# Second layer of a two-layer network: a new order of ScalarE and VectorE work, and an intermediate in PSUM

**Trace summary.** How to read it: one execution, slowest core, us unless ns; L and a number is a source line. 1 busy time by engine, 2 the same in 40 slices (tenths; PEclk the granted TensorE clock), 3 DMA queues, 4 the chain that set the end, 5 groups by cost and what they waited for, 6 DMA issues and landing times.

```text
span 969.0 us, 14130 instructions
## 1 busy us (share of the span) xinstructions
PE 916.2 (95%) x5550; PEld 742.3 (77%) x5550; DVE 484.5 (50%) x622; ACT 415.4 (43%) x697; POOL 359.4 (37%) x288
## 2 busy tenths in 40 slices
PE   7699999999999999999999997997997997998996
PEld 6588888888888888888887875885885885886784
DVE  7633223323233222310217767776777676677664
ACT  1253332223223223223556555555555555555453
POOL 6475434433334433432554222222223222223222
PEclk7899999999999999999999998998999999999899
DMA  7545321122112122100332001001001000100000
GB/s 196 147 123 135 90 68 37 36 56 84 37 37 69 44 64 69 28 1 33 115 98 83 1 0 66 1 1 57 10 0 33 34 0 4 62 1 0 33 1 32
DMA packets 17153, 48.13 MB, mean 50 GB/s; under 512 B 2752, under 2 KB 2752, under 8 KB 17088
## 3 DMA queue, kind: packets, MB, share of 16 engines
q1 hardware_dynamic: 17088, 47.23, 16.9%
HBM read 37.79 MB, written 9.44 MB: 49 GB/s over the span
## 4 chain that ended last, share of the span: by engine, by line
PE 57%; DVE 27%; ACT 10%; issue 3%; POOL 1%; DMA 0%; POOLq 0%; ACTq 0%; DVEq 0%
PE bank L378 25%; PE bank L397 24%; DVE shared L615 11%; DVE shared L613 6%; DVE g L621 5%; ACT shared L494 5%; ACT shared L496 5%; PE bank L315 3%; DVE shared L611 3%; PE bank L333 2%; PE bank L340 1%; PE bank L345 1%; PE bank L309 1%; PE bank L353 1%; POOL shared L704 0%
## 5 line engine op out<-in xcount | busy, mean ns | idle before, releaser
L691 POOL TENSOR_TENSOR g_lo<-g,g_hi 128x512 fp32r<-128x512 f32 x192 | 249.0, 1297 | 521.6 <-ACT g_hi L473 521.6
L397 PE MATMUL bank<-g_hi,w_hi 128*128 128x512 f32 x576 | 233.1, 405 | 34.6 <-ACT x_out L467 21.0
L397 PE MATMUL bank<-g_lo,w_hi 128*128 128x512 f32 x576 | 228.3, 396 | 0.0
L397 PE MATMUL bank<-g_hi,w_lo 128*128 128x512 f32 x576 | 228.1, 396 | 0.0
L473 ACT ACTIVATE g_hi<-g 128x512 fp32r<-128x512 f32 x192 | 121.2, 631 | 131.0 <-PE bank L397 105.9
L378 PE MATMUL bank<-x_hi,w_hi 128*128 128x512 f32 x576 | 168.3, 401 | 0.0
L397 PEld LDWEIGHTS bank<-g_hi,w_hi 128*128 128x128 f32 x576 | 109.7, 191 | 72.0 <-ACT g_hi L473 23.4
L378 PE MATMUL bank<-x_hi,w_lo 128*128 128x512 f32 x576 | 164.8, 395 | 0.0
L378 PE MATMUL bank<-x_lo,w_hi 128*128 128x512 f32 x576 | 162.8, 391 | 0.0
L615 DVE SCALAR_TENSOR_TENSOR shared<-shared 128x512 f32<-128x512 f32 x96 | 142.4, 1483 | 3.3
L494 ACT ACTIVATE shared<-shared 128x512 f32<-128x512 f32 x96 | 60.7, 632 | 170.4 <-DVE shared L615 170.4
(11 more groups left out here) (63 smaller groups left out, 584.4 us busy)
## 6 DMA issues: line engine op xcount, KB each, us to landing
w_raw<-w_in SPq DMA_DIRECT2D x32, 384.0 KB, 3.2
shared<-aqk_in SPq DMA_DIRECT2D x44, 192.0 KB, 3.6
v_sb<-v_in SPq DMA_DIRECT2D x24, 256.0 KB, 4.2
shared<-aqk_in SPq DMA_DIRECT2D x48, 96.8 KB, 3.8
mid<-x_out SPq DMA_DIRECT2D x6, 768.0 KB, 3.8
shared<-mid SPq DMA_DIRECT2D x6, 768.0 KB, 5.5
out<-x_out SPq DMA_DIRECT2D x5, 768.0 KB, 4.0
out<-x_out SPq DMA_DIRECT2D x3, 256.0 KB, 2.4
```

The lines of the kernel that those rows point to most:

```text
L397: mm = nc.tensor.matmul(acc[m][:, :], wp[:, f, cols], gp[:, tile % GB, :], start=(f == 0 and n == 0), stop=(f == FT - 1 and n == 2))
L691: nc.gpsimd.tensor_tensor(g_lo[:, tile % GB, :], g[:, tile % GB, :], g_hi[:, tile % GB, :].bitcast(F32), ALU.subtract).then_inc(glo_ready, 1)
```

**Timings so far.**

| what | value |
|---|---|
| median of 3 runs | 970.9 us (970.53 to 972.66) |
| profiled execution, its own time | 970.7 us |
| span of its profile | 969.0 us |
| busy, TensorE matmul | 916.2 us (95%) |
| busy, VectorE | 484.5 us (50%) |
| busy, ScalarE | 415.4 us (43%) |
| busy, GpSimd | 359.4 us (37%) |
| mean of VectorE's rounding (L611) | 418 ns |
| mean of VectorE's gate (L621) | 692 ns |
| mean of ScalarE's turns (L487), Abs (L494), Sin (L496), g_hi (L473) | 583, 632, 632, 632 ns |
| 740 to 840 us: TensorE busy, granted clock | 89.77 us, 0.93 |
| 440 to 540 us: TensorE busy, granted clock | 98.14 us, 1.00 |

**Task.**

```python
def _attn_ref(q, k, v, alpha):            # (4, 8, 768, 48) each
    ...
    for t in range(S):
        state = alpha[:, :, t, :, None] * state + np.einsum('bhd,bhe->bhde', k[:, :, t], v[:, :, t])
        y[:, :, t] = np.einsum('bhd,bhde->bhe', q[:, :, t], state)

def _moe_ref(x, w_in, w_out):             # 3072 tokens, 384 -> 2048 -> 384
    h = x @ w_in
    sp = np.where(h > 20.0, h, np.log1p(np.exp(np.minimum(h, 20.0))))
    g = h * np.tanh(sp)
    return (g @ w_out).astype(np.float32)

def _moe2_ref(x, w_in, w_out):            # same sizes
    h = x @ w_in
    g = h * np.cos(h)
    return (g @ w_out).astype(np.float32)
```

**Change tried.** On VectorE a step of the second layer now has the reduction of tile s first and the gate of tile s-1 behind it. On ScalarE the step is turns of s, g_hi of s-2, cosine of s-1. GpSimd makes g_lo of tile s-2. VectorE's first partial difference goes to bank 7 of PSUM (`part`) instead of the SBUF tile it shared with the result. TensorE waits for g_lo only ahead of the first matmul that reads it.

```diff
--- before.py
+++ after.py
@@ -383,7 +383,6 @@
             def second_product(tile):
                 f, j = tile % FT, tile // FT
                 pe.wait_ge(ghi_ready, tile + 1)
-                pe.wait_ge(glo_ready, tile + 1)
                 if tile == 0:
                     pe.wait_ge(sum_ready, 4)
                 for m in range(KT):
@@ -394,6 +393,8 @@
                             pe.wait_ge(acc_act, 2 * (j - 1) + m // 2 + 1)
                     cols = slice(DM + m * P, DM + (m + 1) * P)
                     for n, (wp, gp) in enumerate(((w_hi, g_hi), (w_lo, g_hi), (w_hi, g_lo))):
+                        if m == 0 and gp is g_lo:
+                            pe.wait_ge(glo_ready, tile + 1)
                         mm = nc.tensor.matmul(acc[m][:, :], wp[:, f, cols], gp[:, tile % GB, :],
                                               start=(f == 0 and n == 0), stop=(f == FT - 1 and n == 2))
                 mm.then_inc(out_done, 1)
@@ -496,8 +497,6 @@
                 nc.scalar.activation(here, here, ACT.Sin, scale=-1.0, bias=TWO_PI / 4).then_inc(r_ready, 1)
 
             def step(s):
-                if alive(s - 1) and s - 1 >= TILES:
-                    cosine(s - 1)
                 if alive(s - 1) and s - 1 < TILES:
                     g_part(s - 1)
                 if alive(s):
@@ -505,8 +504,10 @@
                         mish(s)
                     else:
                         turns(s)
+                if alive(s - 2) and s - 2 >= TILES:
+                    g_part(s - 2)
                 if alive(s - 1) and s - 1 >= TILES:
-                    g_part(s - 1)
+                    cosine(s - 1)
                 if s % FT == LAG - 1 and s > FT:
                     take_acc(s // FT - 1)
                 piece = split_at(s)
@@ -606,13 +607,14 @@
 
             def reduce_angle(tile):
                 n = tile - TILES
+                part = banks[7][:, :]
                 un, tn, h = u[:, tile % 2, :], t[:, tile % 3, :], h_bank[tile % 4][:, :]
                 dve.wait_ge(u_ready, n + 1)
                 nc.vector.tensor_scalar(un, un, ROUND, ROUND, ALU.add, ALU.subtract).then_inc(um_ready, 1)
                 dve.wait_ge(um_ready, n + 1)
-                nc.vector.scalar_tensor_tensor(tn, un, -C1, h, ALU.mult, ALU.add).then_inc(rr_ready, 1)
+                nc.vector.scalar_tensor_tensor(part, un, -C1, h, ALU.mult, ALU.add).then_inc(rr_ready, 1)
                 dve.wait_ge(rr_ready, n + 1)
-                nc.vector.scalar_tensor_tensor(tn, un, -C2, tn, ALU.mult, ALU.add).then_inc(w_ready, 1)
+                nc.vector.scalar_tensor_tensor(tn, un, -C2, part, ALU.mult, ALU.add).then_inc(w_ready, 1)
 
             def gate(tile):
                 dve.wait_ge(r_ready, tile - TILES + 1)
@@ -622,10 +624,10 @@
                                         ALU.mult).then_inc(g_ready, 1)
 
             def step(s):
+                if alive(s) and s >= TILES:
+                    reduce_angle(s)
                 if alive(s - 1) and s - 1 >= TILES:
                     gate(s - 1)
-                if alive(s) and s >= TILES:
-                    reduce_angle(s)
                 if s % FT == LAG - 1 and s > FT:
                     take_acc(s // FT - 1)
                 c = chunk_at(s, 2)
@@ -718,8 +720,9 @@
                     decay_state(c)
 
             def step(s):
-                if alive(s - 1):
-                    g_rest(s - 1)
+                back = 2 if s - 2 >= TILES else 1
+                if alive(s - back) and (s - back < TILES) == (back == 1):
+                    g_rest(s - back)
                 piece = split_at(s)
                 if piece is not None and piece % 2 == 0:
                     split_w(piece)
```

**After the run.** Run time went down by 5.8%.

The changed kernel takes 914.36 us (913.75 to 915.04, 4 runs) against 970.71 us for the kernel before in the same comparison. The ratio is 0.9417, with a 95% interval of 0.9401 to 0.9433: 56.35 us less. The profiled execution took 914.64 us and its span is 912.9 us.

The account below looks back on a forecast made before the run. A ScalarE-VectorE ring of 4.65 us a tile bounds the second layer; opened, TensorE's 4.08 does. Start 510.16, 95 tiles 387.6, four products at 2.04, copy and store 4, offset 1.7, stalls 2: 914 us, range 908 to 926.

Parts of the forecast that it names:

- the layer's start: Start of the sum: the first tile of the second layer leaves TensorE at 510.16 us.
- 95 tiles at 4.08 us: Second layer after its first tile, at TensorE's time per tile: 387.6 us, giving 897.8.
- four second products: TensorE's work after the 95 tiles, at 2.04 us each, making 906 us.
- the last copy and store: End of the kernel after the final products: about 4 us added.
- the profile's offset: Constant of 1.7 us added to the timeline's end, making 912 us.
- 2 us for small stalls: Allowance for five block boundaries and the two table loads at the second layer's start, making 914 us.
- The delay of g_hi and g_lo: Both come a step later; g_lo some 10.7 us after the tile's first product, wanted by TensorE at 12.2: holds.
- would lie off the path: VectorE's last reduction, reading one operand from PSUM, may fall to about 0.7 us, without bearing on the pace.
- one ring over two engines: Second layer before: ScalarE and VectorE wait for each other, setting a pace of 4.65 us a tile.
- the ring's opening on VectorE's side: VectorE reduces tile s during ScalarE's cosine of s-1, gate following; VectorE needs 3.28 us a tile, under 4.08.

**Why the prediction was right, and what it left out.**

**The main cause.** Before, the second layer ran in a closed ring: ScalarE's Abs and Sin waited for VectorE's last reduction, and VectorE's gate, which stood ahead of the next reduction, waited for the Sin. That reduction took 1.48 us where 0.69 was its work; the rest was a wait for GpSimd. One round took 4.65 us a tile, and TensorE needed 4.08 us. The change takes what these engines need under 4.08, so TensorE sets the pace: in the trace after, successive tiles start 4.08 us apart and ScalarE waits 1.78 us in a plain tile for TensorE's product. With three matmuls a tile taken out of the second layer the changed kernel fell by 61.0 us to 853.33, while the kernel before fell by only 3.9 us to 966.57. That shows which engine bound each of them.

**The size.** 970.9 to 914 us was forecast and 914.36 measured (range 908 to 926). The sum was the layer's start, 95 tiles at 4.08 us, four second products, the last copy and store, the profile's offset, and 2 us for small stalls. Without the 2 us these terms make 911.6, and the profiled execution took 914.6. The 3.0 us between are 0.3 at the layer's start, 0.8 in the 95 tiles, 1.5 in the last second products and 0.5 in the last copy and store, which took 4.5 us (908.44 to 912.9) where 4 was forecast. In the trace after, the first turns start at 510.43 and the last at 898.79, so 388.4 us for 95 tiles against 387.6 forecast. The stalls, though, are for the most part not where the forecast put them, at the block boundaries and the table loads, and that 2 us came so near is in part luck. About 1.1 us goes in the last three tiles: no first products stand between the second products any more, and each waits for GpSimd's low part. The first and the last of these rows of the timeline after show one of them, TensorE's first read of g_lo in the last tile but one starting 0.69 us after the matmul ahead of it instead of 0.23:

```profile
903.31 0.39 PE L398 MATMUL bank<-g_hi,w_lo 128*128 128x512 f32 x1
...
904.00 0.19 PEld L398 LDWEIGHTS bank<-g_lo,w_hi 128*128 128x128 f32 x1 [0.73 <-POOL g_lo L693]
904.00 0.50 PE L398 MATMUL bank<-g_lo,w_hi 128*128 128x512 f32 x1 [0.30 <-POOL g_lo L693]
```

**The delay of g_hi and g_lo.** It was forecast to fit, g_lo 10.7 us after the tile's first product and wanted at 12.2. In the trace after, the tile whose turns start at 792.71 has its g_lo finished at 803.37 (802.07 + 1.30), 10.66 us later. TensorE did not wait for it in the steady part.

**What the prediction left out: the place in PSUM is no side matter.** It said that the shorter last reduction "would lie off the path". In the new order that is so: with the intermediate put back into SBUF the kernel took 914.40 us. But in the old order that reduction lay in the ring, and its shortening alone took the ring to about 3.86 us (4.65 - 1.48 + 0.69), under 4.08. With the place in PSUM alone and no change of order the kernel took 912.64 us. So the change holds two cures, each enough. Their gains don't add, since both end at TensorE's time.

**Why the reduction was slow.** The prediction took its 1.48 us as given. It computes for 0.69 us or less and waits for GpSimd the rest of the time. Both its operands lay in SBUF, and whenever it was issued during GpSimd's low-part subtraction it ended 0.54 to 0.56 us after that, whatever the length of either: 1.50 us behind an instruction of 1.29 us, 1.22 us when it was issued later behind one of 1.30, 0.94 us behind one of 0.74. With VectorE's order alone turned round it ran clear of GpSimd and took 0.69 us. Halving GpSimd's columns in the kernel before gave 916.11 us, with neither part of the change made. So GpSimd was in the ring, and the prediction's "one ring over two engines" was one engine short. In the trace before, the way round is the gate (790.92), g_hi (791.65), GpSimd's g_lo (792.36 to 793.65), the reduction's end 0.56 us after it (794.21), Abs (794.24), Sin (794.90) and the next gate (795.57), 4.65 us. VectorE's rounding and first reduction ended at 792.7 and had time to spare.

The Trainium skill, "SBUF — State Buffer", section "Who interferes with whom", says that a VectorE instruction with two SBUF inputs contends with a GpSimd instruction that reads SBUF, and one with at most one SBUF input outside the two-port modes doesn't. The trace agrees on both: with one operand in PSUM the reduction takes 686 ns right under GpSimd's instruction (794.53 in one of 793.90 to 795.20).

**The order is an arrangement of three engines.** With only VectorE's reduction and gate exchanged, and ScalarE still making g_hi of the same tile in the same step, the kernel took 1004.84 us, 34 us more than before. The ring is then g_hi, Abs, Sin, turns, three reductions and the gate, 4.85 us. ScalarE's new order (turns ahead of the cosine, g_hi one step later, and g_lo with it on GpSimd) is what makes VectorE's pay; which of its parts does it wasn't run apart. The prediction named only the ring's opening on VectorE's side and didn't price this. It came out right because the whole arrangement was there.

**The clock.** TensorE's long waits before the change went with a mean granted clock of 0.93 of full speed (2.4 GHz) in 740 to 840 us. After the change it is 1.00 there. That isn't a second source of the gain. While the ring set the pace, TensorE's slower stretches only used up its slack, as the 966.57 us with less TensorE work shows.

**What wasn't tried.** TensorE's later wait for the low part was not run by itself; it isn't needed for the gain, as the kernel with the place in PSUM alone took 912.64 us without it. Nor was ScalarE's new order run without VectorE's.

**What to carry to other kernels.**

When two engines show waits for each other of the same length in every period, add up the ring and compare it with the busiest engine's time per tile. Anything that brings the ring below that is worth the whole difference, and nothing more is gained by a second cure, so try the smallest edit first (here one operand's place). When an operation takes longer than its neighbour of the same form, look at what runs on the other engines during it before taking its duration as its cost: the ring can close over an engine that no semaphore names. When an order is changed, write out the new ring across all engines: half of a good reordering was slower than none.

**What the runs showed of the hardware that wasn't expected.**

- VectorE's last reduction on 128x512 fp32, with two SBUF inputs, issued during a GpSimd subtraction that reads SBUF, ended 0.54 to 0.56 us after GpSimd's end. GpSimd wasn't slowed by it: its mean is 1289 ns before, with the overlap, and 1303 ns after. The plain subtraction of x_lo shows the same with VectorE's order alone turned round: 1.36 us from 798.61 for 0.68 elsewhere, ending 0.55 us after GpSimd's end at 799.42.
- One tensor input isn't safe in every form. In the trace after, VectorE's rounding, with its only tensor input in SBUF, was issued at 524.15 during GpSimd's subtraction for w_lo (523.70 to 525.55): it took 1.69 us in place of 0.43 and ended 0.29 us after GpSimd.
- Writing the intermediate to PSUM and reading it back on VectorE cost next to nothing: 696 ns for the writer (687 when it wrote SBUF), 686 ns for the reader.
- Half the columns on GpSimd took 0.74 us for 1.29 us, so by those two about 0.19 us of the instruction doesn't shrink with its size (2 x 0.74 - 1.29).
